# Two y groups summed bank by bank, small subtractions on GpSimd, and another order of weight pieces and W blocks

**Trace summary.** How to read it: one execution, slowest core, us unless ns; L and a number is a source line. 1 busy time by engine, 2 the same in 40 slices (tenths; PEclk the granted TensorE clock), 3 DMA queues, 4 the chain that set the end, 5 groups by cost and what they waited for, 6 DMA issues and landing times.

```text
span 1172.1 us, 15589 instructions
## 1 busy us (share of the span) xinstructions
PE 1116.8 (95%) x5614; PEld 1044.0 (89%) x5614; DVE 888.6 (76%) x1586; ACT 588.8 (50%) x1143; POOL 36.9 (3%) x35
## 2 busy tenths in 40 slices
PE   8879978899989999899998999999999989999997
PEld 7769967899979999799997999988999979999897
DVE  6788888886687767878667877678776687764876
ACT  8776654445554445534555444554345554444443
POOL 6500000000000000000000000000000000000000
PEclk9989999999999999999999999999999999999999
DMA  9554423454243442344422434324344244432330
GB/s 332 201 208 161 160 76 130 149 219 144 75 144 140 157 155 94 103 149 134 177 96 95 156 128 156 127 93 152 132 156 138 80 141 143 157 125 94 125 128 30
DMA packets 31933, 163.01 MB, mean 139 GB/s; under 512 B 3441, under 2 KB 3441, under 8 KB 31857
## 3 DMA queue, kind: packets, MB, share of 16 engines
q1 hardware_dynamic: 31856, 162.02, 39.3%
HBM read 137.50 MB, written 24.51 MB: 138 GB/s over the span
## 4 chain that ended last, share of the span: by engine, by line
PE 74%; DVE 12%; ACT 6%; issue 3%; DVEq 0%; ACTq 0%
PE ps L993 25%; PE ps L995 25%; PE ps L994 24%; DVE u L768 2%; DVE u L762 2%; ACT gp L513 1%; DVE blocks L774 1%; DVE gp L801 1%; DVE ring L851 1%; ACT ring L576 1%; DVE yx L753 1%; ACT yx L474 1%; DVE second L813 1%; DVE second L774 1%; ACT second L521 1%
## 5 line engine op out<-in xcount | busy, mean ns | idle before, releaser
L993 PE MATMUL ps<-yx,ring 128*128 128x432 f32 (+1 forms) x588 | 215.7, 367 | 32.8 <-ACT blocks L533 9.6
L994 PE MATMUL ps<-yx,ring 128*128 128x432 f32 (+1 forms) x588 | 211.5, 360 | 0.0
L995 PE MATMUL ps<-yx,ring 128*128 128x432 f32 (+1 forms) x588 | 211.0, 359 | 0.0
L801 DVE TENSOR_TENSOR gp<-blocks,gp 128x432 fp32r<-128x432 f32 (+1 forms) x200 | 118.9, 603 | 56.7 <-ACT blocks L521 55.8
L993 PE MATMUL ps<-gp,wo_hi 128*128 128x432 f32 (+1 forms) x448 | 160.3, 358 | 0.0
L995 PE MATMUL ps<-gp,wo_hi 128*128 128x432 f32 (+1 forms) x448 | 159.9, 357 | 0.0
L994 PE MATMUL ps<-gp,wo_lo 128*128 128x432 f32 (+1 forms) x448 | 159.6, 356 | 0.0
L540 ACT ACTIVATE gp<-second 128x432 fp32r<-128x432 f32 (+1 forms) x168 | 92.4, 560 | 132.7 <-DVE second L813 132.6
L993 PEld LDWEIGHTS ps<-yx,ring 128*128 128x128 f32 x588 | 110.9, 189 | 53.9 <-issue 26.6
L762 DVE TENSOR_TENSOR u<-ps,s 128x432 f32<-128x432 f32 (+1 forms) x140 | 84.6, 604 | 91.6 <-PE ps L995 83.2
L993 PE MATMUL ps<-vx,ring 128*128 128x432 f32 (+1 forms) x392 | 144.2, 368 | 8.5 <-ACT blocks L521 6.0
(11 more groups left out here) (118 smaller groups left out, 1826.8 us busy)
## 6 DMA issues: line engine op xcount, KB each, us to landing
ring<-weight_slots SPq DMA_DIRECT2D x120, 896.0 KB, 4.6
weight_slots<-ring SPq DMA_DIRECT2D x20, 896.0 KB, 4.5
kq<-in_kq_dram SPq DMA_DIRECT2D x23, 512.0 KB, 5.1
second<-in_v_dram SPq DMA_DIRECT2D x6, 864.0 KB, 6.8
out_dram<-second SPq DMA_DIRECT2D x6, 864.0 KB, 3.6
piece<-in_w_out_dram SPq DMA_DIRECT2D x14, 256.0 KB, 4.4
raw<-in_w_gv_dram SPq DMA_DIRECT2D x12, 256.0 KB, 4.6
w_in_raw<-in_w_in_dram SPq DMA_DIRECT2D x2, 1024.0 KB, 10.6
```

The costliest lines, as they stand in the source:

```text
L801: nc.vector.tensor_tensor(g_block(group, b, 1), block_tile(group, b), g_block(group, b, 0).bitcast(F32), ALU.subtract).then_inc(g_split, 1)
L993: nc.tensor.matmul(acc, w_h, x_h, start=start, stop=False, skip_group_check=more)
L994: nc.tensor.matmul(acc, w_l, x_h, start=False, stop=False, skip_group_check=more)
L995: return nc.tensor.matmul(acc, w_h, x_l, start=False, stop=stop, skip_group_check=more)
```

**Starting point.**

| quantity | before |
|---|---|
| median of 3 runs | 1177.86 us (1177.69 to 1177.87) |
| the profiled execution's own time | 1173.91 us |
| its span in the profile | 1172.1 us |
| TensorE matmul busy | 1116.8 us (95%), 5614 instructions |
| VectorE busy | 888.6 us (76%) |
| ScalarE busy | 588.8 us (50%) |
| GpSimd busy | 36.9 us (3%), 35 instructions |
| granted TensorE clock, 0 to 40 us / 40 to 80 us / 80 to 120 us | 1.00 / 0.88 / 0.95 of full speed |
| TensorE busy in 40 to 80 us, 160 to 200 us, 240 to 280 us | 31.59, 31.50, 40.00 us of 40 |
| first matmul of an h group | 65.82 us into the span |
| first h groups: one group's first eviction to the next one's | 70.55, 79.92, 89.20, 98.65 us |

**Computes.**

```
qn, kn = q / (norm(q over tokens) + 1e-6), k / (norm(k over tokens) + 1e-6)
a = softmax(kn.T @ qn / tau)                  # C x C
x = v @ a                                     # N x C
y = leaky_relu(x @ w_in, 0.01) @ w_out        # 256 -> 2048 -> 256
out = (sigmoid(y @ w_gate) * (y @ w_val)) @ w_out2   # 256 -> 1536 -> 256
```

**Patch.** Six things change. (1) The last two h groups are added into y together, bank by bank, where before group 6 was added to all four banks and group 7 then finished them one by one; the order of banks changes too, and with it the order of the y splits and of the group ahead on ScalarE and VectorE. (2) GpSimd makes the weight-slot sums, the v sums of the first pair, and the low halves of the group ahead; VectorE makes all low halves of w_in. (3) In the first pair the weight slots and w_out pieces move in the order: before the high half of a slot comes between the first and second eviction of each group; now, for the first two groups, after the fourth, and the w_out pieces always after the fourth. (4) W blocks 6 and 7 come inside and behind the first h group. (5) The loads of w_in come behind the last load of k and q, and the load of v behind both. (6) There are more warming matmuls (128 x 128, unread) around the softmax: 4, 12 and 6 instead of 2, 4 and 1.

```diff
-WARM_START, WARM_NORM, WARM_SOFTMAX, WARM_TURN = 6, 2, 4, 1
+WARM_START, WARM_NORM, WARM_SOFTMAX, WARM_TURN = 6, 4, 12, 6
...
-        Y_BANKS = ((0, 1), (0, 0), (1, 1), (1, 0))
+        Y_BANKS = ((0, 0), (0, 1), (1, 1), (1, 0))
...
-                if slot == KQ_SLOTS - 3:
-                    load_w_in(0)
+            load_w_in(0)
+            load_w_in(1)
             load_v(0)
-            load_w_in(1)
-            load_piece(0)
-            load_v(1)
+            for n in range(3):
+                load_piece(n)
...
-            pool.wait_ge(att_step, RK)
-            for n in range(EARLY, len(IN_PIECES)):
-                pool.wait_ge(w_in_hi_done, n + 1)
-                nc.gpsimd.tensor_tensor(in_piece(w_in_lo, n), ...)
+            def slot_sums_(group):
...
+                nc.gpsimd.tensor_tensor(s_1, a21, a22, ALU.add).then_inc(slot_step, 1)
+                nc.gpsimd.tensor_tensor(s_3, a11, a21, ALU.subtract).then_inc(slot_step, 1)
+                pool.wait_ge(slot_step, 3 * n + 1)
+                nc.gpsimd.tensor_tensor(s_2, s_1, a11, ALU.subtract).then_inc(slot_step, 1)
+                pool.wait_ge(slot_step, 3 * n + 3)
+                nc.gpsimd.tensor_tensor(s_4, a12, s_2, ALU.subtract).then_inc(slot_sums, 1)
...
+            pool.wait_ge(split_used, SPLIT)
+            for which in range(4):
+                v_sums_(0, which)
+            for k in range(HG):
+                slot_sums_(("h", 0, k))
+            slot_sums_(("gate", 0, 0))
+            slot_sums_(("value", 0, 0))
+            for p in range(LAST):
+                for b in range(4):
+                    g_lo(("h", p + 1, 0), b)
+                if p == 0:
+                    for j in range(1, GG):
+                        slot_sums_(("gate", 0, j))
+                        slot_sums_(("value", 0, j))
...  ScalarE, end of the h groups
+                y_hi_(p, 0)
                 y12_copy(p)
+                for m in range(1, 5):
+                    y_hi_(p, m)
                 if p < LAST:
-                    ahead = ("h", p + 1, 0)
-                    for m in range(3):
-                        y_hi_(p, m)
-                    s1_copy(ahead)
-                    y_hi_(p, 3)
-                    g_evict(ahead, 0)
-                    g_evict(ahead, 1)
-                    y_hi_(p, 4)
-                    g_evict(ahead, 2)
-                    s1_copy(("gate", p, 0))
-                    y_hi_(p, 5)
-                    y_hi_(p, 6)
-                    g_evict(ahead, 3)
...
+                    s1_copy(("h", p + 1, 0))
+                y_hi_(p, 5)
+                y_hi_(p, 6)
+                if p < LAST:
+                    for b in range(4):
+                        g_evict(("h", p + 1, 0), b)
                 for j in range(GG):
                     gate, value = ("gate", p, j), ("value", p, j)
+                    s1_copy(gate)
...  VectorE, first pair
                     first_sums(group)
-                    if p == 0:
-                        slot_sums_(coming)
                     g_lo(group, 0)
-                    if p == 0:
+                    if p == 0 and k >= 2:
                         slot_lo_(coming)
-                        for n in PIECES_BY[k]:
-                            piece_lo_(n)
...
                     for b in range(1, 4):
                         g_lo(group, b)
+                    if p == 0 and k < 2:
+                        slot_lo_(coming)
+                    if p == 0:
+                        for n in PIECES_BY[k]:
+                            piece_lo_(n)
...  VectorE, gate groups
-                    if p == 0 and j + 1 < GG:
-                        slot_sums_(("gate", 0, j + 1))
...
-                    if j == 0 and p < LAST:
-                        for b in range(4):
-                            g_lo(ahead, b)
...
+                    elif j == 0:
+                        dve.wait_ge(g_split, 4 * (HG * (p + 1) + 1))
                     c22_add(value)
...  TensorE
             def y_last(p):
-                pe.wait_ge(g_split, 4 * (HG * p + k) + 4)
                 for c, j in Y_BANKS:
-                    for b in ((1, 2), (0, 3))[j]:
-                        mm = y_term(group, b, c, False, b >= 2)
+                    for k in (HG - 2, HG - 1):
+                        for b in ((1, 2), (0, 3))[j]:
+                            pe.wait_ge(g_split, 4 * (HG * p + k) + b + 1)
+                            mm = y_term(("h", p, k), b, c, False, k == HG - 1 and b >= 2)
                     mm.then_inc(y_bank, 1)
...
+            for n in range(6):
+                W_block(n)
             group_first(("h", 0, 0))
+            W_block(6)
             group_last(("h", 0, 0))
+            W_block(7)
...
-                y_blocks(p, HG - 2, (0, 1, 2, 3))
                 y_last(p)
```

More of the change, by code:

```diff
@@ L209, in build @@
             sem(n) for n in ("kq_hi_done", "kq_split_done", "low_copied", "added", "rq_mm"))
-        w_in_hi_done, w_in_first, w_in_done = (sem(n) for n in ("w_in_hi_done", "w_in_first", "w_in_done"))
+        w_in_hi_done, w_in_done = (sem(n) for n in ("w_in_hi_done", "w_in_done"))
         W_mm, W_copied = (sem(n) for n in ("W_mm", "W_copied"))
@@ L232, in build @@
         IN_PIECES = [(f, d) for f in range(F1 // BANK) for d in range(CB)]
-        PIECES_BY = ((1, 2), (3, 4), (5, 6), (7, 8, 9), (10, 11), (12, 13), (), ())
+        PIECES_BY = ((0, 1), (2, 3, 4), (5, 6), (7, 8, 9), (10, 11), (12, 13), (), ())
         def in_piece(t, n):
@@ L311, in load_piece @@
                     sp.wait_ge(v_split, 7)
+                    load_v(1)
                 if n >= 3:
@@ L355, in _ @@
                 for n in PIECES_BY[k]:
-                    load_piece(n)
+                    if n + 3 < len(PIECES):
+                        load_piece(n + 3)
                 if k == HG - 2:
@@ L406, in _, with v_sums_ @@
                 kq_lo(ROUNDS - 1, slot)
-            pool.wait_ge(att_step, RK)
-            for n in range(EARLY, len(IN_PIECES)):
-                pool.wait_ge(w_in_hi_done, n + 1)
-                nc.gpsimd.tensor_tensor(in_piece(w_in_lo, n), in_piece(w_in_raw, n),
-                                        in_piece(w_in_hi, n).bitcast(F32), ALU.subtract).then_inc(w_in_done, 1)
+            def v_sums_(p, which):
+                n = HALVES[p]
+                v11, v12, v21, v22 = (v_raw(p, c, j) for c in range(2) for j in range(2))
+                t1, t2, t4 = (prep[:, m, 0:n] for m in range(3))
+                if which == 0:
+                    pool.wait_ge(v_in, 16 * (p + 1))
+                    nc.gpsimd.tensor_tensor(t1, v12, v11, ALU.subtract).then_inc(v_sums, 1)
+                elif which == 1:
+                    pool.wait_ge(v_sums, 4 * p + 1)
+                    nc.gpsimd.tensor_tensor(t2, v22, t1, ALU.subtract).then_inc(v_sums, 1)
+                elif which == 2:
+                    nc.gpsimd.tensor_tensor(v12, v22, v12, ALU.subtract).then_inc(v_sums, 1)
+                else:
+                    pool.wait_ge(v_sums, 4 * p + 2)
+                    nc.gpsimd.tensor_tensor(t4, v21, t2, ALU.subtract).then_inc(v_sums, 1)
@@ new lines, in slot_sums_ @@
+            def slot_sums_(group):
+                kind, _, k = group
+                n = MADE_AT[group]
+                a21, a11, a22, a12, s_2, s_3, s_1, s_4 = (raw_of(group)[:, m, :] for m in range(8))
+                if kind == "h":
+                    pool.wait_ge(W_copied, CB * (2 * k * P // BANK + 1))
+                else:
+                    pool.wait_ge(gv_in[n % 2], 16 * (k + 1))
+                nc.gpsimd.tensor_tensor(s_1, a21, a22, ALU.add).then_inc(slot_step, 1)
[4 more added lines that the diff above has]
+                nc.gpsimd.tensor_tensor(s_4, a12, s_2, ALU.subtract).then_inc(slot_sums, 1)
@@ new lines, in g_lo @@
+            def g_lo(group, b):
+                _, p, k = group
+                pool.wait_ge(g_whole, 4 * (HG * p + k) + b + 1)
+                nc.gpsimd.tensor_tensor(g_block(group, b, 1), block_tile(group, b), g_block(group, b, 0).bitcast(F32),
+                                        ALU.subtract).then_inc(g_split, 1)
+            pool.wait_ge(split_used, SPLIT)
[3 more added lines that the diff above has]
+                slot_sums_(("h", 0, k))
@@ L455, in y12_copy @@
                 n = HALVES[p]
-                act.wait_ge(y_bank, 4 * p + 1)
+                act.wait_ge(y_bank, 4 * p + 2)
                 act.wait_ge(v_split, 7 * min(p + 2, PAIRS))
@@ L486, in group_place_free @@
                     kind, p, k = before
-                    if kind == "h" and k < HG - 1:
-                        act.wait_ge(y_mm, (HG - 1) * p + k + 1)
+                    if kind == "h" and k < HG - 2:
+                        act.wait_ge(y_mm, (HG - 2) * p + k + 1)
                     elif kind == "h":
@@ L572, in slot_hi_ @@
                 if x == 1:
-                    act.wait_ge(w_in_first, EARLY)
-                    act.wait_ge(w_in_done, len(IN_PIECES) - EARLY)
```

(109 more changed lines are left out.)

**Effect.** Faster: a run takes 1.7% less time than it did.

The changed kernel takes 1157.55 us (median of 4 runs, 1156.07 to 1158.03) against 1177.78 us for the kernel before (1174.79 to 1177.87) in the same comparison: 20.2 us less, ratio 0.9834 with a 95% interval of 0.9816 to 0.9851.

A forecast was written before the change was run, and what follows sets the result against it. The prediction took TensorE to bound the kernel, busy 1116.8 of 1172.1 us, with idle time to win. Its terms, 7 + 3 + 3 + 2 + 2 + 3 = 20 us, some overlapping, gave 1160 us, between 1151 and 1172.

The forecast's parts named there:

- this wait: First pair's gate and value groups: TensorE's 9.6 us wait for the sigmoid eviction shrinks as GpSimd makes slot sums; 7 us off.
- the step that failed: First pair's h groups: VectorE sets the 9.35 us period; without four sums it falls to 8.8 us, 3 us over six groups.
- the waits there: First two h groups: TensorE's 6.0 us wait for the eviction shrinks without slot and pieces between their sums; 3 us off.
- the clock behind them: After the first two h groups' waits: the granted clock that fell there no longer does; 2 us off.
- W blocks in gaps and loads in another order: W blocks moved into gaps, and loads ordered for k and q first; 2 us off.
- y splits that come earlier: Each pair's end: earlier y splits leave VectorE free, removing most of 5.6 us and part of 8.2 us; 6 us off.
- the first gate group's copy: Pair ends: this copy now stands behind four evictions, which gives back 3 us of the 6 us.
- The forecast's way to the other side: GpSimd's slower low halves and slot sums delay VectorE and ScalarE, giving 1182 us; chance of slower by over 0.2%: 0.09.

**Why the total was right and several of its terms were not.**

**The main cause.** The kernel is faster mainly because the weight-slot sums of the first pair's gate and value groups left VectorE. ScalarE copies the next slot in a fixed place ahead of the sigmoid that TensorE waits for; before, that copy waited 1.69 us for VectorE's last sum, and TensorE about 2 us, in four of the six gate groups. The stretch of these groups, from the first gate matmul to the second h group of the next pair, fell from 91.74 to 82.54 us. With the sums of ten slots (groups 1 to 5) alone back on VectorE it took 92.58 us, and the kernel 1167.61 us, 0.9923 of the kernel before instead of 0.9834. The prediction named this wait and took 7 us for it; the stretch gave 9.2 us. The term was low, because the stretch lost more than the waits for the sigmoid: these fell there from 9.6 to 3.4 us, one of 1.2 us for a product of the value group to 0.4 us, one of 0.75 us for a sum of the first value group went, and the granted clock between 200 and 240 us rose from 0.96 to 1.00. In the first gate group the wait for the sigmoid did not fall (1.65 before, 1.68 us after): there GpSimd's sums were not ahead, as is told below.

**The h groups of the first pair: the step that failed.** The prediction said that VectorE sets their period, that four sums of 0.28 us leave it, and that it falls to TensorE's 8.8 us. It did not: VectorE's first sums (u2) of the eight groups start 9.45 us apart on average before (68.49 to 134.65 us, seven periods) and 9.63 us after (66.77 to 134.19 us). The chain of work that ended last shows why in the kernel before; one group, start, duration, engine and line:

```profile
96.53 0.61 DVE u L762
...
97.23 0.62 DVE u L768
...
97.95 0.62 DVE blocks L774
...
98.65 0.57 ACT gp L513
99.22 0.34 ACT blocks L521
...
99.60 0.96 ACT ring L576
...
100.58 1.09 DVE ring L851
101.68 0.60 DVE wo_lo L831
102.28 1.20 DVE w_lo L831 x2
103.48 0.53 DVE blocks L780
```

It goes to and fro between ScalarE and VectorE, and the slot sums (lines 841 to 846) are not in it: VectorE made them, from 98.47 to 99.48 us, while ScalarE evicted. So taking them off an engine that is busy 88% of the time between 80 and 120 us took nothing off the chain; that is read from the chain, and no run moved these sums alone. What is in it, beside sums and evictions, is the slot's two halves (lines 576, 851) and the pieces of the output weights that are split there (line 831). The change moved the pieces from VectorE's place in the chain to ScalarE's; the chain of the changed kernel:

```profile
99.74 1.09 DVE ring L876
100.83 0.53 DVE blocks L820
...
101.38 0.54 ACT gp L560
...
103.31 0.52 ACT wo_hi L611
103.83 1.04 ACT w_hi L611 x2
104.87 0.42 ACT s L528
```

Line 611 is the pieces' high half, ahead of the group copy on line 528 that the next sums need. With 12 of the 14 pieces left unsplit in the changed kernel, the period fell from 9.63 to 8.67 us on average and the stretch of these h groups from 91.95 to 86.07 us. That shows that the pieces were on the chain after the change. Before it, the period with three pieces took 9.99 us and those with two 9.31 to 9.39 us.

**The first two h groups and the start.** The prediction took 3 us for the waits there, 2 us for the clock behind them and 2 us for W blocks in gaps and loads in another order. The wait for the eviction in the h groups did fall, from 6.0 us (5.3 of them at the first two groups) to 0.2 us. In its place came 1.6 us for a group copy, 1.3 us for a u3 sum, and 1.75 us ahead of the very first h group, where GpSimd's first slot sum was slow. The clock did rise, with the warming matmuls ahead of it (they were not tested alone): the first eight W matmuls started 0.36 to 0.57 us apart before; after, they started 0.22 to 0.24 us apart from the second on, and the granted clock while the W blocks were made rose from 0.88 to 1.00, between 66 and 80 us from 0.77 to 0.91. But the first W matmul started no earlier (53.42 us before, 54.19 after), twelve W matmuls, some 2.8 us at 0.23 us, now lie inside the stretch of the h groups, and behind the first groups the chain above sets the pace. First gate matmul: 156.17 us before, 156.33 us after. All these terms, 10 us of the sum with the 3 us above, came to nothing together; what each of the moves at the start gave or cost was not tested.

**The pair ends.** The prediction took 6 us off for y splits that come earlier and gave 3 us back for the first gate group's copy. Measured were 6.9 us off over the six pairs behind the first. The waits for the y splits (5.6 us) went and the wait for the eviction of the group ahead stayed at 6.7 us, as forecast; the copy shows as a new wait of 0.40 to 0.47 us for the first gate group's second sum (u3), 2.8 us over the six pairs with a group ahead, near its 3 us. What was too small is the gain: the wait for the first value group's u3 sum, 1.0 to 1.07 us in each steady pair before, went as a whole, and the prediction had counted it as a part of 8.2 us (that total fell only to 7.1 us because new waits are on the same line: the one just named, and 2.4 us in the first pair's h groups). The cause is a pair of moves. With the low halves of the group ahead back on VectorE, the gate and value groups of a steady pair took 76.15 us instead of 75.31, and the kernel 1163.93 us; with group 6 added to y before group 7 again, its h groups took 78.53 us instead of 77.39, and the kernel 1164.80 us. Yet bank by bank alone, in the kernel before, gave no difference that was measured (ratio 0.9993, 0.9979 to 1.0007): the h groups of a pair got 0.34 us shorter and TensorE's waits behind them stayed. Early banks gain little until VectorE's order uses them. The order of the y splits, changed with them, was not tested by itself.

**The forecast's way to the other side.** GpSimd's low halves do take 1.13 us against 0.60 us on VectorE, near the 1.2 us estimated. In the steady pairs TensorE waited for none of them: they are due only when the first value group's third sum overwrites their source, and they were done by then. In the first pair a little of that way came true. The four low halves stand on GpSimd ahead of the next slot's sums, and ScalarE's copy of that slot, ahead of the sigmoid, waited for those:

```profile
155.43 4.36 POOL L443 TENSOR_TENSOR gp<-second,gp 128x432 fp32r<-128x432 f32 x4 [23.01 <-ACT second L568]
161.68 0.95 ACT L622 ACTIVATE ring<-raw 128x896 fp32r<-128x896 f32 x1 [0.55 <-POOL raw L438]
```

TensorE waited 1.68 us for the sigmoid there; with the four low halves back on VectorE the copy did not wait and TensorE waited 1.00 us.

**The sum.** 20 us were forecast and 20.2 us measured, but partly by luck: two terms that were too small (7 for 9.2 us, 3 for 6.9 us) and 10 us of terms that gave nothing leave 15.9 us in the two traces. The other 4.3 us lie between the profiled executions and the medians: that of before was 3.9 us below its median, that of after 0.5 us above. What sets them was not settled. A hint is that the first pair's gate and value groups, in the kernel before with the last two y groups summed bank by bank and nothing else changed, took 94.78 us at a granted clock of 0.91 and 0.88 in the two halves from 160 to 240 us, against 91.74 us at 0.96 in both in the trace of before. The change took most of the waits of this stretch away; that the spread between executions comes from the clock there was not shown.

**What to carry to other kernels.**

Before work is moved off a busy engine, follow the chain of waits through one period and see whether that work is in it: four sums a slot off VectorE gave some 9 us where a copy on another engine stood waiting for them, and, as the chain of waits has it, nothing where they ran beside it. Splits inserted into a loop belong where neither engine of the chain passes them, and the engine that takes them can slow the chain in another way: with the splits on GpSimd VectorE's own operations grew longer, and the kernel took 1155.82 us (ratio 0.9830), no timed difference to the changed kernel. An earlier result is worth little until the consumer's fixed order reads it earlier, so the two have to be moved together and tested together.

**What the runs showed of the hardware.**

VectorE and GpSimd slow each other down by the kind of operands. With both halves of the output-weight pieces made on GpSimd, VectorE's subtractions of 432 columns with both operands in SBUF took 1139 instead of 621 ns and those of 896 columns 1665 instead of 1092 ns between 80 and 112 us, and those with one operand in PSUM 608 ns as ever. The Trainium skill, page "SBUF — State Buffer", section "Who interferes with whom", states that a VectorE instruction with two SBUF inputs contends with a GpSimd instruction that reads SBUF, and one with at most one such input, outside the 2-port modes that it describes, does not; the traces agree, with these numbers.

The other way round, GpSimd's first slot sum took six times as long as the next. GpSimd's timeline in the changed kernel:

```profile
58.00 2.75 POOL L433 TENSOR_TENSOR raw<-raw 128x128 f32<-128x128 f32 x1 [3.56 <-ACT raw L600]
60.72 0.46 POOL L434 TENSOR_TENSOR raw<-raw 128x128 f32<-128x128 f32 x1
```

VectorE made the low halves of v, seven operations with both operands in SBUF and no pause between them, from 56.72 to 60.43 us. GpSimd's sum ended 0.3 us after the last of them. Where a GpSimd slot sum met a single such instruction of VectorE (the low half of a slot, 63.15 to 64.33 us), it took 1.19 us and ended likewise 0.3 us after it. So a row of such instructions on VectorE seems to hold up one on GpSimd for the whole row and not for one instruction only; that was seen in the trace and not tested by itself. This is part of the 1.75 us that TensorE lost ahead of the first h group.
